# Rebuilt prologue and expert hand-over, and router logits kept in free columns of the score bank

## What was changed

Three places are rewritten.

The prologue: one common order of steps becomes one order for each engine, values of the third tile are loaded ahead of the first dense weights, the transposed x goes to two banks in turn, and TensorE issues nine extra products with the identity whose results nothing reads.

The steady blocks: the router's logits go to columns 256 onwards of the first score bank instead of the shared bank `turn`; VectorE reads them there and the copies to `lg` go away. The logits move from sites 7, 15, 23 to 9, 13, 21, where attention has steps too; `sum` moves from three to four sites behind `scores`.

The end of the dense layer: the transposition of gathered rows moves ahead of the last `down`; GpSimd's two clears of `xg` wait for the last `g_lo`; the logits of the last block are read in PSUM; `x1` is split into high and low parts and the product with `hot` becomes fp32r products of both (twelve fp32 products before, 24 fp32r ones after); the first quarter of the first expert's `up` is issued by parts as they come; the second slot's rows are taken before the remaining weights are split; list loads and the last wait for the scatters move from GpSimd to SyncE.

```diff
 ATTENTION = []
 for _j, _b in enumerate((5, 13, 21)):
-    ATTENTION += [(_b, "scores", _j), (_b + 1, "exp", _j), (_b + 3, "sum", _j), (_b + 4, "probs", _j),
+    ATTENTION += [(_b, "scores", _j), (_b + 1, "exp", _j), (_b + 4, "probs", _j), (_b + 4, "sum", _j),
                   (_b + 6, "values", _j), (_b + 8, "x", _j)]
-ROUTER = [(5, "x1", 0), (7, "logits", 0), (11, "x1", 1), (15, "logits", 1), (19, "x1", 2), (23, "logits", 2),
+ROUTER = [(5, "x1", 0), (9, "logits", 0), (11, "x1", 1), (13, "logits", 1), (19, "x1", 2), (21, "logits", 2),
           (24, "route", 0), (25, "rexp", 0), (26, "gate", 0), (27, "ranks", 0), (28, "place", 0)]
 ROUTER_LAST = [(5, "x1", 0), (6, "logits", 0), (7, "x1", 1), (8, "logits", 1), (9, "x1", 2), (10, "logits", 2),
                (10, "route", 0), (11, "rexp", 0), (12, "gate", 0), (12, "ranks", 0), (13, "place", 0)]
-PROLOGUE = [("scores", 0), ("scores", 1), ("exp", 0), ("exp", 1), ("probs", 0), ("sum", 0), ("scores", 2), ("exp", 2),
-            ("sum", 1), ("values", 0), ("probs", 1), ("sum", 2), ("x", 0), ("values", 1), ("w_in", 0), ("probs", 2),
-            ("x", 1), ("w_in", 1), ("values", 2), ("x", 2), ("w_in", 2)]
+PROLOGUE_PE = [("scores", 0), ("scores", 1), ("probs", 0), ("values", 0), ("scores", 2), ("x", 0), ("probs", 1),
+               ("values", 1), ("probs", 2), ("x", 1), ("values", 2), ("x", 2)]
+PROLOGUE_ACT = [("exp", 0), ("probs", 0), ("exp", 1), ("x", 0), ("probs", 1), ("exp", 2), ("probs", 2), ("x", 1),
+                ("w_in", 0), ("x", 2), ("w_in", 1), ("w_in", 2)]
+PROLOGUE_DVE = [("scores", 0), ("scores", 1), ("sum", 0), ("values", 0), ("scores", 2), ("x", 0), ("sum", 1),
+                ("values", 1), ("sum", 2), ("values", 2), ("x", 1), ("w_in", 0), ("x", 2), ("w_in", 1), ("w_in", 2)]
 AHEAD = 3
-T_STEPS = ("probs", "x", "x1", "logits", "ranks")
+T_STEPS = ("probs", "x", "x1", "ranks")
...
@@ -482,11 +490,11 @@
             load_v(0, flat(v_sb), v_ld)
             load_qk(2, flat(q_pre[:, 1]), flat(k_pre[:, 1]), pre_qk_ld[1])
             load_v(1, flat(v_pre[:, 0]), pre_v_ld[0])
+            load_v(2, flat(v_pre[:, 1]), pre_v_ld[1])
             load_in(0)
-            load_v(2, flat(v_pre[:, 1]), pre_v_ld[1])
-            sp.wait_ge(v_full, 2)
+            load_out(0)
+            sp.wait_ge(v_full, 3)
             load_in(1)
-            load_out(0)
...
@@ -501,6 +509,16 @@
                 sp.dma_start(wr[:, n, 1:NL], w_gate[n * P:(n + 1) * P, :]).then_inc(wr_ld, 16)
                 with nc.allow_non_contiguous_dma(reason="one column of routing weights"):
                     sp.dma_start(wr[:, n, 0:1], w_skip[n * P:(n + 1) * P].rearrange("(p o) -> p o", o=1)).then_inc(wr_ld, 16)
+            sp.wait_ge(ready, 5)
+            for n in range(6):
+                sp.dma_start(lists.rearrange("(n p r) c -> n p (r c)", n=6, p=P)[n, :, :],
+                             empty[:, :].bitcast(F32)).then_inc(emptied, 16)
...
@@ -521,8 +539,25 @@
                     for n in range(BT):
                         store(B - 1, n)
+                    sp.wait_ge(h_full, (BLOCKS - 1) * FT)
+                    for n in range(BT):
+                        sp.wait_ge(pairs_st[n], 16 * (BLOCKS - 1))
+                    carry(sp)
+                    load_list(0, list_ld[0])
             for B in range(BLOCKS):
                 run(B)
+            def load_lists():
+                for n in range(BT):
+                    sp.wait_ge(pairs_st[n], 16 * BLOCKS)
+                sp.wait_ge(xg_ld[0], 32)
+                carry(sp)
+                for s in (1, 0, 2):
+                    load_list(s, list_ld[s])
+                for s in range(3, E):
+                    load_list(s, lists_ld)
             def load_raw(s, par, expert):
...
@@ -645,10 +676,6 @@
             pool.memset(xg[0][:, :, :].rearrange("p a d -> p (a d)"), 0.0).then_inc(ready, 1)
             pool.iota(columns[:, :], pattern=[[1, SLOT]], base=0, channel_multiplier=0,
                       allow_small_or_imprecise_dtypes=True).then_inc(ready, 1)
-            for n in range(BT):
...
@@ -659,15 +686,10 @@
             pool.wait_ge(h_full, BLOCKS * FT)
             pool.iota(iota_slot[:, :], pattern=[[1, MORE]], base=0, channel_multiplier=0,
                       allow_small_or_imprecise_dtypes=True).then_inc(ready, 1)
+            pool.wait_ge(glo_done, BLOCKS * FT)
             pool.memset(xg[1][:, :, :].rearrange("p a d -> p (a d)"), 0.0).then_inc(ready, 1)
             pool.memset(xg[2][:, :, :].rearrange("p a d -> p (a d)"), 0.0).then_inc(ready, 1)
             sort(BLOCKS - 1)
-            for n in range(BT):
-                pool.wait_ge(pairs_st[n], 16 * BLOCKS)
-            pool.wait_ge(xg_ld[0], 32)
-            carry(pool)
-            for s in (1, 0, 2):
-                load_list(s, s * N, list_ld[s])
             for n in range(BT):
                 pool.wait_ge(x1_st[n], 32 * BLOCKS)
...
@@ -783,12 +800,12 @@
                     last.then_inc(v_full, 1)
                 elif step == "x":
                     if is_first(B):
-                        wait(pe, first_x_free, j)
+                        wait(pe, first_x_free, j - 1)
                         pe.wait_ge(s_free, 2)
                     else:
                         turn_is_free(B, step, j)
                     pe.wait_ge(v_free, T + 1)
-                    to = x_bank(B)
+                    to = x_bank(B, j)
...
@@ -804,15 +821,17 @@
                     last.then_inc(t_full, 1)
                 elif step == "logits":
-                    turn_is_free(B, step, j)
+                    pe.wait_ge(t_free, use(B, "x1", j) + 1)
+                    if j == 0:
+                        wait(pe, route_step, ROUTE * R)
                     if isinstance(B, int) and B == 1 and j == 0:
                         pe.wait_ge(wr_ld, 16 * 8)
                         carry(pe)
                     for dc in range(DC):
                         for c in range(4):
-                            last = pe.matmul(turn[c * 32:(c + 1) * 32, 0, 0:NL], x1T[:, dc, c * 32:(c + 1) * 32],
+                            last = pe.matmul(lg[c * 32:(c + 1) * 32, j, :], x1T[:, dc, c * 32:(c + 1) * 32],
                                              wr[:, dc, :], start=(dc == 0), stop=(dc == DC - 1))
-                    last.then_inc(t_full, 1)
+                    last.then_inc(lg_full, 1)
...
             pe.wait_ge(ready, 2)
-            for step, j in PROLOGUE:
-                if step != "w_in":
-                    attend(-1, 1, step, j)
+            def keep_running(to, n):
+                for _ in range(n):
+                    pe.matmul(to, ident[:, :], ident[:, :], start=True, stop=True)
+            for step, j in PROLOGUE_PE:
+                attend(-1, 1, step, j)
+                if (step, j) == ("values", BT - 1):
+                    keep_running(turn[:, 0, 0:P], 3)
+                elif (step, j) == ("x", BT - 1):
+                    keep_running(turn[:, 0, 0:P], 6)
             blocks(pe, run)
             down(BLOCKS - 1, FT - 2)
-            down(BLOCKS - 1, FT - 1)
-            def last_turned(j):
-                pe.wait_ge(y_free, BT * (BLOCKS - 1) + j + 1)
-                for dc in range(DC):
-                    last = pe.transpose(last_turn[j][:, dc * P:(dc + 1) * P], x1[:, j, dc * P:(dc + 1) * P], ident[:, :])
-                last.then_inc(last_x1_full, 1)
-            def last_logits(j):
-                pe.wait_ge(last_x1_done, j + 1)
-                for dc in range(DC):
-                    for c in range(4):
-                        r = slice(dc * P + c * 32, dc * P + (c + 1) * 32)
-                        last = pe.matmul(last_lg[j][c * 32:(c + 1) * 32, :], x1T_last[:, j, r], wr[:, dc, :],
-                                         start=(dc == 0), stop=(dc == DC - 1))
-                last.then_inc(last_lg_full, 1)
-            last_turned(0)
-            last_turned(1)
-            last_logits(0)
-            last_turned(2)
-            last_logits(1)
-            last_logits(2)
             pe.wait_ge(xg_ld[0], 32)
-            pe.wait_ge(last_lg_done, BT)
             for dc in range(DC):
                 for a in range(2):
                     c = (dc % 2) * SLOT + a * P
                     pe.matmul(s_ps[:, dc // 2, c:c + P], xg[0][:, a, dc * P:(dc + 1) * P], ident[:, :],
                               start=(dc % 2 == 0 and a == 0), stop=False)
+            down(BLOCKS - 1, FT - 1)
+            for j in range(BT):
+                pe.wait_ge(y_free, BT * (BLOCKS - 1) + j + 1)
+                for dc in range(DC):
+                    last = pe.transpose(last_turn[j][:, dc * P:(dc + 1) * P], x1[:, j, dc * P:(dc + 1) * P], ident[:, :])
+                last.then_inc(last_x1_full, 1)
+            def last_logits(j):
+                for dc in range(DC):
+                    for c in range(4):
+                        r = slice(dc * P + c * 32, dc * P + (c + 1) * 32)
```

(183 more changed lines are left out.)

33 lines of the change are left out of this document (15 added, 18 removed).

## What the kernel has to compute

```python
# 1: attention in chunks of 32 queries, window of 16 + 32 + 8 keys and 8 memory keys; 4 x 8 heads, 768 x 64
scores = scale * q_c @ k_full.T;  a = softmax(scores);  x = a @ v_full          # x: 3072 x 512
# 2: a dense layer, w_in 512 x 2048, w_out 2048 x 512
h = x @ w_in;  x = (h * cos(h)) @ w_out
# 3: routed experts, 8 of them, w1 512 x 1024, w2 1024 x 512
do_compute = x @ w_skip > 0
logits = x @ w_gate;  e = argmax(logits);  gate_w = softmax(logits)[e]
out = x;  out[do_compute] += gate_w * (relu(x @ w1[e]) @ w2[e])
```

## Baseline

| what | value |
|---|---|
| median of three runs | 860.64 us |
| the profiled execution, its time | 860.12 us |
| its span in the trace | 858.5 us |
| TensorE busy with products | 820.1 us (96%) |
| TensorE weight loads (overlap the products) | 724.2 us (84%) |
| VectorE / ScalarE / GpSimd busy | 512.7 / 464.1 / 82.5 us |
| TensorE busy in 0-40 us | 24.4 us |
| TensorE busy in 40-640 us | 18.99 + 397.32 + 139.66 + 40.00 = 596.0 us |
| TensorE idle, waiting for `xgT_lo` of VectorE (L962) | 2.5 us in two waits, the longest 1.4 us |
| last product starts / span ends | 846.28 / 858.5 us |

### Its profile

One profiled execution on the slowest core, in us unless ns is written; L12 is line 12 of the kernel. 1 busy time (PEld: TensorE's weight loads), 2 busy tenths in 40 slices (PEclk: granted clock), 3 DMA queues, 4 the chain that ended last, 5 costly groups with the idle time before them and its releaser, 6 DMA issues. The chain is left out here.

```text
span 858.5 us, 19371 instructions
## 1 busy us (share of the span) xinstructions
PE 820.1 (96%) x8088; PEld 724.2 (84%) x8088; DVE 512.7 (60%) x1045; ACT 464.1 (54%) x819; POOL 82.5 (10%) x108
## 2 busy tenths in 40 slices
PE   5799999999999999999999999999998999999994
PEld 4688888888888888888888888888896889999993
DVE  4577655555565556455555555564546777865551
ACT  3577765565564556655555655574445555554430
POOL 2000000010001001000100010010211622111000
PEclk9899999999999999999999999999999999999998
DMA  7942031103220420321032204101008598555200
GB/s 258 340 135 78 25 112 63 63 25 115 76 69 11 153 75 26 112 63 63 26 111 71 64 17 149 49 2 74 2 12 289 198 382 305 207 191 211 110 14 27
DMA packets 40033, 93.87 MB, mean 109 GB/s; under 512 B 6559, under 2 KB 6559, under 8 KB 39936
## 3 DMA queue, kind: packets, MB, share of 16 engines
q1 hardware_dynamic: 35968, 86.01, 28.5%
q0 software_dynamic: 3968, 6.52, 2.4%
HBM read 78.16 MB, written 17.00 MB: 111 GB/s over the span
## 5 line engine op out<-in xcount | busy, mean ns | idle before, releaser
L856 PE MATMUL h_ps<-xT_hi,in_hi 128*128 128x384 f32 x512 | 181.2, 354 | 1.4 <-DVE xT_lo L1239 1.4
L856 PE MATMUL h_ps<-xT_hi,in_lo 128*128 128x384 f32 x512 | 173.0, 338 | 0.0
L856 PE MATMUL h_ps<-xT_lo,in_hi 128*128 128x384 f32 x512 | 172.5, 337 | 0.0
L870 PE MATMUL y_ps<-out_hi,g_hi 128*128 128x512 f32 x384 | 151.4, 394 | 7.4 <-DVE g_lo L1344 7.4
L870 PE MATMUL y_ps<-out_hi,g_lo 128*128 128x512 f32 x384 | 152.6, 397 | 0.0
L870 PE MATMUL y_ps<-out_lo,g_hi 128*128 128x512 f32 x384 | 152.0, 396 | 0.0
L1056 ACT ACTIVATE hs<-h_ps 128x384 f32<-128x384 f32 x128 | 62.3, 487 | 155.4 <-PE h_ps L856 155.4
L1338 DVE TENSOR_SCALAR whole<-us 128x384 f32<-128x384 f32 x128 | 45.8, 358 | 135.4 <-ACT us L1057 133.6
L1080 ACT ACTIVATE us<-us 128x384 f32<-128x384 f32 x128 | 67.2, 525 | 85.4 <-DVE us L1340 85.1
L856 PEld LDWEIGHTS h_ps<-xT_hi,in_hi 128*128 128x128 f32 x512 | 96.7, 189 | 4.5 <-DVE xT_lo L1239 1.6
L856 PEld LDWEIGHTS h_ps<-xT_lo,in_hi 128*128 128x128 f32 x512 | 97.0, 189 | 1.5
(11 more groups left out here) (184 smaller groups left out, 1277.8 us busy)
## 6 DMA issues: line engine op xcount, KB each, us to landing
raw_a<-w SPq DMA_DIRECT2D x32, 512.0 KB, 7.4
raw_b<-w SPq DMA_DIRECT2D x32, 512.0 KB, 7.0
k_sb<-qk SPq DMA_DIRECT2D x22, 512.0 KB, 4.6
v_sb<-v SPq DMA_DIRECT2D x22, 512.0 KB, 3.6
x_mid<-x SPq DMA_DIRECT2D x24, 256.0 KB, 4.6
out<-x SPq DMA_DIRECT2D x24, 256.0 KB, 4.9
q_sb<-qk SPq DMA_DIRECT2D x22, 256.0 KB, 3.2
in_raw<-w_in SPq DMA_DIRECT2D x4, 1024.0 KB, 6.1
```

The source lines that it names most:

```text
L856: last = pe.matmul(h_ps[:, f % 2, 0:BN], w[:, dc, f * P:(f + 1) * P], x[:, half, dc, :], start=(n == 0), stop=(n == 3 * DC - 1))
L870: last = pe.matmul(y_ps[:, j, :], g[:, f % RING, j * P:(j + 1) * P], w[:, f, :], start=(f == 0 and n == 0), stop=(f == FT - 1 and n == 2))
```

## Timing with the edit

New time over old: 0.9763, so faster.

The changed kernel takes 840.11 us (median of four runs, 839.54 to 841.34); the kernel before, in the runs beside it, 860.93 us. The ratio is 0.9763, with a 95% interval of 0.9744 to 0.9781.

A forecast was written before the change was run, and what follows sets the result against it. The prediction took TensorE to bound the kernel, busy 397.3 of 400 us in the blocks. Prologue -4.5, blocks -2.5 and hand-over -5 sum to -12, so 848.6 us, taken as 849 us for small losses; range 844 to 854.5 us.

The forecast's parts named there:

- the hand-over to the experts: End of the dense layer into the experts: waits, products with hot and first products get shorter; term -5 us.
- the tail behind the last product: End of the kernel, after the last product: claimed to stay as it was, no gain set down.
- the earlier start: Prologue: with an order per engine the third tile's chain ends at about 22 us, first up product 3 us earlier.
- TensorE bounds the blocks: Blocks: TensorE busy 397.3 of 400 us, so time can be won mainly where it waits, at the dense layer's two ends.
- some of the small waits: Blocks: some small waits for g_lo may go; inside the -2.5 us blocks term, with no size of its own.
- The logits: Blocks: each group costs TensorE about 0.45 us; sharing a site with attention's small products saves perhaps 0.15 us of each of 18.
- the whole term for the blocks: Blocks: logits sharing sites with attention's small products, plus some small waits for g_lo; -2.5 us together.
- The clock at the start: First up step, at granted clock 0.58, takes 3.8 us against 2.1 later; extra products keeping the clock up save 1.5 us.
- The walk through VectorE's passes: Prologue: third tile's chain followed from 12.3 us, each VectorE pass about 0.7 us, to about 22 us.
- the second slot's wait: Expert slots, counted in the hand-over term: the second slot's wait of 1.1 us goes.
- the wait before the last down but one: Hand-over: this 1.27 us wait goes when GpSimd no longer clears beside VectorE, and pays for the moved transpositions.
- The rival: Blocks: logits among attention's steps hold TensorE for x1T or the bank, 0.8 us at 18 places; about 863 us; slower 0.02.

## Afterwards

### Why it came out 8.8 us faster than forecast

**The main cause.** The kernel got 20.8 us faster because waits of TensorE, changes between its large and small products and stretches at half its clock went in the blocks (12.0 us), and because the hand-over to the experts (4.7 us) and the tail behind the last product (3.9 us) got shorter. Two pieces hold more than the difference to the forecast: blocks that gave back 9.0 us without the clock where 2.5 had been set down, and a tail 3.9 us shorter where nothing had been. The clock gave 1.5 us more than forecast, and the earlier start, 3 us in the sum, did not come. All these are stretches between the same instructions of the two profiled executions, which differ by 20.6 us.

**TensorE bounds the blocks.** Right: it was busy for 397.3 of 400 us. The conclusion drawn from it, that time can be won mainly at the two ends and 2.5 us in the blocks, is the step that missed: without the clock they gave 9.0 us. Nine waits for `g_lo` (the low part of the dense layer's hidden values, made by VectorE), three of 1.0 us in block 0 and six of 0.17 in blocks 1 to 6, made 4.0 us; with the slower steps around them the six short ones cost 0.44 us each. All nine had one cause, the row sums of attention that stood in VectorE's order ahead of the chain that makes `g_lo` (1.1 us). Moving that one step in the kernel before, and nothing else, removed all nine and took 5.7 us off (ratio 0.9943, 0.9925 to 0.9961): 3.0 us in the three long waits and 2.7 in the six short ones by its trace. The forecast spoke of "some of the small waits" and did not count them; the view of TensorE's waits had them, with the engine and the line.

**The logits.** The mechanism was right, that a group of small products is cheaper beside other small products, and its size too small: 0.15 us each in 18 places was forecast (2.7 us; the whole term for the blocks was 2.5). With the logits put back alone between big products a block took 78.49 and not 77.91 us: 0.58 us a block, 3.5 us in six blocks. A step that was taken as 0.45 us costs 0.58, as the first big product behind it takes 0.28 and not 0.17 us. Ahead of attention's scores the same logits add 0.37 us, and beside a transposition of `probs` 0.51, so the third place of each block gives only 0.07. The Trainium skill, TensorEngine Tiling (Array Packing), section Key Properties, says that a change of tiling mode drains TensorE. By that rule groups of 128x32 and 64x32 tiles between big 128x128 products cost a switch at each end, and two groups side by side share one; the trace agrees in direction, with 0.37 us for logits ahead of scores and 0.58 for logits alone.

**The clock at the start.** Right in kind, half in size: 1.5 us were forecast for the first up step, whose granted clock was 0.58. There was a second stretch at half the clock, at 36 us, behind a 2.1 us wait for the first `g_lo`; the page gives one mean for each slice of 21 us and does not tell the two apart, while the window of 36 to 39 us shows 0.50. Without the nine extra products the changed kernel takes 3.2 us more: both stretches are back, and block 0 takes 77.5 us and not 74.5. In the changed kernel the wait of 2.3 us that ends at 34 us is still there, and the clock stays at 1.00 through it. That is not sure to be so: with the third tile's scores moved ahead and the nine products in place, the clock fell at 34.9 us, near the end of the same wait, and block 0 took 76.0 us.

**The earlier start.** Wrong: 3 us were forecast and none came. TensorE stops in the middle of equal products that wait for nothing, in the kernel before until 14.66 us and in the changed one until 14.56, and what stands behind this stop takes 10.6 and 10.7 us to the first up product. The walk through VectorE's passes began at 12.3 us, ahead of the stop, and took the handing over from engine to engine as free. In all eight traces the stop ended 1.3 to 1.5 us after a transfer of 16 KB in the instruction queue, so that the next instructions came late is the likely reading of it. The small products also stay slow for longer: a group of four transpositions takes about 1.1 us until 21 us in the changed kernel, where the one before has 0.63 to 0.71 us from 18.8 us on (granted clock 1.00 in both). Which of the two weighs more was not separated; moving the third tile's scores ahead of the stop did not bring the start forward (26.42 us).

**The hand-over to the experts.** Right: 5 us were forecast with the second slot's wait, and 4.7 were measured, 4.0 up to the first expert product and 0.7 in the first slot. The products with `hot` ended 3.2 us after they began, where 2.8 had been set down and 5.45 were before. No run took the single pieces of this term apart, so that the wait before the last down but one fell (1.27 to 0.33 us) because GpSimd's clears were held back is not shown.

**The tail.** "The tail behind the last product stays" is the other step that missed: it went from 12.2 to 8.4 us. Behind its first 2.8 us, which are the same in both kernels, it consists of GpSimd's control instructions, which the profile does not count as busy: a branch over the unused slots, 2.9 us to the next instruction, and a closing instruction, DRAIN, of 6.0 us. After the change these are 0.5 and 4.9 us. It is not the wait for the last scatters, which the change moved to SyncE: moving that alone left the kernel where it was (ratio 1.0001, 0.9986 to 1.0017). Twenty idle clears at the head of GpSimd's program brought 2.1 us of the step behind the branch back. So about half of the gain depends on how many instructions stand ahead of the branch in GpSimd's program, and that it came with the list work that left GpSimd is the likely reading, not shown. The long step has its length from elsewhere: in the four traces that have it, it ends 0.07 to 0.10 us after the last landing of GpSimd's last scatter (852.01 and 851.94 us before), and in the changed kernel GpSimd goes on 2.1 us ahead of that landing. The Trainium skill, Runtime: NRT & Kernel Launch, section Instruction fetch mechanics, says that instructions are fetched in blocks of 256, and that a taken branch to a place outside the two blocks at hand stalls until its block is fetched. By that rule a program longer by a few instructions can lose or win such a stall, and the 2.6 us against 0.5 agree; the tie to the scatter's landing is a thing of these traces alone. The remaining 1.7 us, 1.2 of them in the drain, stay open: that the drain got shorter by the 15 list transfers which left GpSimd's queue was not tried.

**The rival.** That logits among attention's steps would hold TensorE for `x1T` or the bank did not occur: TensorE waited for nothing from 40 to 600 us.

### What to carry to other kernels

When the engine that bounds the kernel is 99% busy, list its waits by releaser and look at what stands ahead of the releasing instruction in its own engine's order: one misplaced step of a side task, 1.1 us long, was worth 5.7 us here. Place groups of small products side by side, and charge one that stands alone with the slower product behind it too. Before a tail is called fixed, split it into its control instructions, and before a prologue's chain is counted, start the count behind the last stop that no wait explains.

### What the runs showed of the hardware

- In the traces of all eight kernels TensorE's sequencer stopped after its 228th record, whatever product stood there, and went on at 14.0 to 15.2 us, while from 12 to 14.5 us the loads kept the DMA engines busy all the time, at 389 to 397 GB/s. Each trace has one transfer of 16 KB in the instruction queue there, and TensorE went on 1.3 to 1.5 us after its end: the earliest ended at 12.6 us (went on at 14.0), the latest at 13.7 (15.2). So the instructions that come next had not arrived, by all that the traces show; no experiment moved the transfer by itself.
- The stretches at half the clock ahead of the last product lasted 3.4 or 6.8 us. One of them fell into the products with `hot` in two runs whose code there was the same as in the changed kernel (granted clock 0.5 from 654.5 and from 651.3 us) and cost 1.5 us each. The four timed executions of the changed kernel differ in the same way: 839.5 and 839.6 us at a mean granted clock of 0.998, 840.6 and 841.3 at 0.995 and 0.996. A difference of that size between two kernels needs a look at the clock first.
- A branch of GpSimd over unused code took 0.5 or 2.6 to 3.1 us to the next instruction, depending on instructions that ran 800 us earlier; the long ones all ended within 0.1 us of the last landing of GpSimd's last scatter.
